# ScalarE copies the first expert's weights instead of GpSimd, with one table set for exponential and logarithm

**Profile.** The page is one execution under the profiler, slowest core; times in us unless marked ns, Lnnn a source line. Parts: engine busy times, 40 slices in busy tenths (PEclk is TensorE's granted clock), DMA queues, the critical chain, the costliest instruction groups (busy, mean ns, idle before and its releaser), DMA issues.

```text
span 1254.4 us, 22314 instructions
## 1 busy us (share of the span) xinstructions
PE 1211.0 (97%) x7266; PEld 1016.0 (81%) x7267; DVE 336.1 (27%) x514; ACT 350.1 (28%) x482; POOL 344.5 (27%) x344
## 2 busy tenths in 40 slices
PE   8995899999999999999999999989999999999998
PEld 7994678888888888888888888778888888888887
DVE  5777621111111111111111111134441413232120
ACT  3443033234342332433333324312121111111111
POOL 5449025134241340331523405232130201110000
PEclk8998699999999999999999999989999999999999
DMA  9995025223232241331423313232121111110001
GB/s 363 397 322 159 26 79 182 70 89 128 69 106 84 74 146 39 109 109 42 135 90 108 109 42 114 95 96 66 51 57 45 51 51 34 59 32 19 26 1 67
DMA packets 44483, 123.57 MB, mean 99 GB/s; under 512 B 5808, under 2 KB 5936, under 8 KB 44400
## 3 DMA queue, kind: packets, MB, share of 16 engines
q1 hardware_dynamic: 25056, 73.80, 17.6%
q0 software_dynamic: 8240, 27.01, 7.6%
q10 hardware_dynamic: 11136, 22.03, 4.6%
HBM read 96.34 MB, written 28.31 MB: 99 GB/s over the span
## 4 chain that ended last, share of the span: by engine, by line
PE 94%; DVE 2%; issue 1%; DMA 1%; ACT 1%; POOL 0%; SPq 0%; POOLq 0%; ACTq 0%; DVEq 0%
PE A_ps L1018 8%; PE A_ps L1020 8%; PE A_ps L1019 8%; PE H_ps L1018 8%; PE Y_ps L1018 8%; PE Y_ps L1020 8%; PE H_ps L1020 8%; PE H_ps L1019 8%; PE Y_ps L1019 8%; PE HT_ps L1049 4%; PE O_ps L961 2%; PE S_ps L937 2%; PE XG_ps L1027 2%; PE G_ps L976 1%; PE C_ps L1020 1%; PE X_ps L1020 1%
## 5 line engine op out<-in xcount | busy, mean ns | idle before, releaser
L388 POOL TENSOR_TENSOR wL<-raw,wH 128x1024 f32 (+1 forms) x72 | 171.8, 2404 | 248.8 <-ACT wH L561 247.3
L835 DVE TENSOR_TENSOR hTL<-HT_ps,hTH 128x1024 fp32r<-128x1024 f32 x55 | 67.3, 1224 | 566.1 <-ACT hTH L545 566.1
L1018 PE MATMUL A_ps<-x2TH,wH 128*128 128x512 f32 (+1 forms) x456 | 176.4, 387 | 1.4 <-DVE x2TL L861 1.4
L1020 PE MATMUL A_ps<-x2TH,wL 128*128 128x512 f32 (+1 forms) x456 | 174.3, 382 | 0.0
L1019 PE MATMUL A_ps<-x2TL,wH 128*128 128x512 f32 (+1 forms) x456 | 174.3, 382 | 0.0
L1018 PE MATMUL H_ps<-wH,xTH 128*128 x424 | 171.5, 404 | 1.3 <-issue 1.2
L1018 PE MATMUL Y_ps<-wH,hTH 128*128 x424 | 167.1, 394 | 2.6 <-DVE hTL L835 2.6
L1020 PE MATMUL Y_ps<-wH,hTL 128*128 x424 | 166.4, 392 | 0.0
L1020 PE MATMUL H_ps<-wH,xTL 128*128 x424 | 166.2, 392 | 0.0
L1019 PE MATMUL H_ps<-wL,xTH 128*128 x424 | 164.7, 389 | 0.0
L1019 PE MATMUL Y_ps<-wL,hTH 128*128 x424 | 164.5, 388 | 0.0
(11 more groups left out here) (185 smaller groups left out, 1465.2 us busy)
## 6 DMA issues: line engine op xcount, KB each, us to landing
raw<-weights SPq DMA_DIRECT2D x76, 512.0 KB, 3.7
y_rows<-ys ACTq DMA_DIRECT2D x53, 256.0 KB, 2.8
vS<-vW SPq DMA_DIRECT2D x24, 520.0 KB, 7.5
kS<-kW SPq DMA_DIRECT2D x24, 344.0 KB, 7.8
qs<-qT SPq DMA_DIRECT2D x24, 256.0 KB, 6.2
x_rows<-xa ACTq DMA_DIRECT2D x24, 256.0 KB, 5.8
out<-raw SPq DMA_DIRECT2D x24, 256.0 KB, 2.0
y_rows<-x_rows ACTq DMA_DIRECT2D x1, 1792.0 KB, 9.4
```

Source lines behind the costliest of these rows:

```text
L388: pool.tensor_tensor(wL[:, bass.ds(at, CH)], raw[j][:], wH[:, bass.ds(at, CH)].bitcast(F32), ALU.subtract).then_inc(w_split, 1)
L835: dve.tensor_tensor(hTL[:], HT_ps[:], hTH[:].bitcast(F32), ALU.subtract).then_inc(hTL_ready, 1)
L1018: mm(out_, xH, wH_, start=first, stop=False)
L1020: return mm(out_, xL, wH_, start=False, stop=last)
```

**Timings so far.**

| what | value |
|---|---|
| time, median of three runs (lowest, highest) | 1261.56 us (1257.05, 1261.84) |
| profiled execution, its own time | 1256.16 us |
| its span | 1254.4 us |
| TensorE busy | 1211.0 us (97%) |
| VectorE, ScalarE, GpSimd busy | 336.1, 350.1, 344.5 us |
| load of one piece, issue to landing | 3.7 us, 512 KB |
| 106 to 140 us: busy TensorE, VectorE, ScalarE, GpSimd | 14.34, 25.81, 5.13, 18.75 us |
| same stretch: mean granted TensorE clock | 0.70 of full speed |

**Computes.**

```python
# attention output, flattened: x is (3072, 512); 8 experts, F = 1024
logits = x @ w_gate
noise_scale = np.log1p(np.exp(x @ w_noise))
noisy_logits = logits + noise_scale * noise
top2 = np.argpartition(-noisy_logits, 2, axis=1)[:, :2]
top2_l = np.take_along_axis(noisy_logits, top2, axis=1)
top2_l = top2_l - top2_l.max(-1, keepdims=True)
top2_w = np.exp(top2_l)
top2_w /= top2_w.sum(-1, keepdims=True) + 1e-09
...
h = np.maximum(x[mask] @ w1[e], 0.0)
out[mask] += top2_w[mask, k, None] * (h @ w2[e])
# then: max(x @ u1, x @ u2, x @ u3) @ u_out
```

**Modification.** GpSimd no longer copies the pieces of the first expert; ScalarE does, two after the attention loop and ahead of the Exp, six after the Ln. ScalarE also asks for one table set, with exponential and logarithm in it, at the start of its stream.

```diff
--- before.py
+++ after.py
@@ -389,9 +389,6 @@
                                    ALU.subtract).then_inc(w_split, 1)
 
             for n in range(EC):
-                pool.wait_ge(w_landed[n % 2], 16 * (n // 2 + 1))
-                pool.tensor_scalar(wH[:, n * CH:(n + 1) * CH], raw[n % 2][:], 1.0, 0.0,
-                                   ALU.mult, ALU.add).then_inc(w_high, 1)
                 low_part(n, n % 2, n * CH)
 
 
@@ -487,6 +484,11 @@
                 act.wait_ge(normed, u + 1)
                 act.dma_start(x_dram[u * P:(u + 1) * P, :], xa[u % XB][:]).then_inc(x_stored[u % XB], 16)
 
+            def first_high(n):
+                act.wait_ge(w_landed[n % 2], 16 * (n // 2 + 1))
+                act.copy(wH[:, n * CH:(n + 1) * CH], raw[n % 2][:]).then_inc(w_high, 1)
+
+            act.preload_act_table_set("natural_log_exp_and_others")
             act.wait_ge(const_dve, 2)
             exps(0)
             for u in range(U + 1):
@@ -499,10 +501,14 @@
                     exps(u + 1)
 
 
+            first_high(0)
+            first_high(1)
             act.wait_ge(r_abs, 1)
             act.activation(R[3][:], R[2][:], ACT.Exp, scale=-1.0).then_inc(r_exp, 1)
             act.wait_ge(r_exp, 1)
             act.activation(R[4][:], R[3][:], ACT.Ln, bias=1.0).then_inc(r_ln, 1)
+            for n in range(2, EC):
+                first_high(n)
             act.wait_ge(r_diff, 1)
             act.activation(m_s[:, 5], m_s[:, 4], ACT.Exp).then_inc(r_a2, 1)
 
```

**Forecast.** The prediction took VectorE's serial routing chain, with ScalarE's Exp and Ln inside it, to bound the stretch from the last gate product to the token table. Plus 3.5, minus 4.8, plus 4.5: about 3 us slower, 1264.5 us, range 1258.5 to 1269.

**After the run.** About level: a run takes 0.22% more time than it did.

The changed kernel takes 1261.99 us (median of 20 runs, 1259.15 to 1265.01); over 20 runs the kernel before takes 1258.90 us (1256.81 to 1262.99). The ratio is 1.0022, with a 95% interval from 1.0013 to 1.0031: slower by about 3 us. Every ratio here is taken to executions of the kernel before that ran beside that kernel, so it is not the quotient of two medians printed in different places.

A forecast was written before the change was run, and what follows sets the result against it.

The forecast's parts named there:

- Absolute value and the sum after Ln: VectorE's routing chain: absolute value probably falls behind GpSimd's first subtraction (about 2 us), sum behind the second (about 1.5).
- Fewer stretches in the two picks of an expert per token: Routing picks: GpSimd waits for loads about a third of the time, so two or three stretches go, minus 3.5.
- Stretches after 128 us: Routing chain, running free there before: two to four stretches of 1 to 2 us, some on one-hot tables; plus 4.5.
- The table load: Between Exp and Ln, on the routing chain: one load of 1.28 us goes, minus 1.3.
- a way to a faster kernel: Routing: absolute value precedes first subtraction, later ones fall between VectorE's instructions; table load and freed picks win, 1257.5 us.

**Why the prediction was right in direction and wrong in its terms.**

The forecast was 1264.5 us, 2.9 us more than the 1261.56 us known then, and the range held the 1261.99 us that came. Of this the direction and the mechanism were foreseen, and the size was luck. Two steps failed. First, the stretches of VectorE's chain after 128 us were put at 4.5 us and cost 7.4, so the routing lost 6.5 us where about 3 were forecast. Second, the rest of the kernel was put at nothing, while 3.1 us came back where the last stage follows on the experts. The two misses cancel by chance. The forecast also rested on three runs of the kernel before, whose median lay 2.7 us above that of 20: against 1258.90 us, 1264.5 is 5.6 us more, and 3.1 us more came.

**The main cause.** GpSimd's subtractions hold VectorE's routing chain. Before, GpSimd began to copy and subtract at 96 us, was done at 126, and stretched six instructions of the chain by 6.4 us together, three with its copies and three with its subtractions. ScalarE can't copy before it leaves the attention loop at 112.6 us, so the subtractions run from 113.9 to 141.6 us, over the whole chain, and eight instructions lose 14.1 us (an equality product takes 2.06 us instead of 0.36, the sum of two masks 2.47 instead of 0.36, a cast of 48 numbers per partition 1.81 instead of 0.19). The chain is held 14.14 - 6.37 = 7.8 us longer than before, and a table load of 1.3 us between Exp and Ln is gone: the routing lost 6.5 us. With the subtractions cut to 16 columns and all else of the change kept, last gate product to token table takes 19.2 instead of 33.3 us and the kernel 1252.2 us (ratio to the kernel before 0.9936). The move alone, without the table set, takes 1261.36 us, ratio 1.0017, and 33.1 us there. The prediction had this mechanism: that the subtractions spread over the whole chain and hold VectorE.

The Trainium skill, "SBUF — State Buffer", section "Who interferes with whom", says that VectorE and GpSimd share one pair of ports to SBUF, held for a whole instruction, and that a VectorE instruction with two SBUF inputs, or a copy or cast in a two-port mode, contends with GpSimd, while a reduction doesn't. The trace agrees. In the kernel before, a sum with one operand in PSUM (`G_ps`) took 0.35 us and the maximum over the experts 0.62 us beside a GpSimd subtraction, while sums, casts and small products from SBUF were held:

```profile
116.41 2.35 POOL L388 TENSOR_TENSOR wL<-raw,wH 128x1024 fp32r<-128x1024 f32 x1 [0.18 <-POOL wH L393]
116.47 0.35 DVE L728 TENSOR_TENSOR R<-R,G_ps 128x192 f32<-128x192 f32 x1
116.85 0.62 DVE L738 TENSOR_REDUCE m_s<-R 128x24 f32<-128x192 f32 x1
```

**Absolute value and the sum after Ln, forecast plus 3.5.** 1.79 + 1.23 = 3.0 us. Nearly right.

**Fewer stretches in the two picks of an expert per token, forecast minus 3.5.** The picks lose 1.70 + 2.05 = 3.75 us to stretches instead of 1.11 + 0.86 + 1.49 + 0.71 + 1.49 = 5.66; with the product ahead of them, 0.71 us before and none now, that is minus 2.6. The forecast saving was 0.9 us too large.

**Stretches after 128 us, forecast plus 4.5.** This step failed by its size. Two to four stretches of 1 to 2 us were forecast. Four came, but they cost the chain 2.11 + 1.57 + 1.62 + 2.07 = 7.4 us (the second is held for 2.15 us, of which 0.58 would have gone by in waiting for other work anyway). An instruction that meets a subtraction at a random moment would on average wait for half of it; here each is held for most of the 2.35 us. GpSimd runs its subtractions in pairs without a gap, so that VectorE, let go at the end of the first, meets the second at once (137.51 and 139.36 us, one behind the other). None fell on the one-hot tables, where they were feared.

**The table load, forecast minus 1.3.** The load of 1.28 us does leave the chain, and the sum of the routing closes with it: 3.0 - 2.6 - 1.3 + 7.4 = 6.5 us. But it is no gain of its own, as the prediction took it where it named it as a way to a faster kernel. With the table set alone the kernel takes 1258.18 us, ratio 0.9995 (0.9982 to 1.0009), and the routing 27.06 us against 26.80. In the changed kernel, taking the table set out again moves the routing from 33.3 to 33.1 us: the load is back, and the sum after Ln takes 0.36 us instead of 1.59. So the load's minus 1.3 and the 1.2 us for the sum after Ln are one thing counted twice with opposite signs: what is gained between Exp and Ln is waited for at the end of the GpSimd instruction. Without long subtractions the load is worth 1.24 us (20.45 against 19.21).

On the load itself, the Trainium skill, "ScalarE: Activation LUTs", section "What ACT_TABLE_LOAD costs", gives about 1283 ns and some 1380 ns of draining for every switch. The load agrees at 1.28 us, but no such draining shows here: from the end of Exp to the start of Ln it is 1.32 us with the load and 0.04 us without. The measurement decides.

**What was not forecast: minus 3.1 us at the start of the last stage.** The prediction put nothing here. From the issue of the last store of expert rows to the last stage's first product it took 18.14 us before and 15.06 us after; 2.4 us of the gain is issue time of GpSimd before its first gather, 3.16 before and 0.79 after. That hangs on GpSimd's stream being eight instructions shorter: with eight one-column fills put where the copies had been, the stage took 17.87 us and the kernel 1264.83 us, ratio 1.0033 (1.0019 to 1.0047). In all six kernels with eight such instructions, copies or fills, the first gather came 5.8 to 6.0 us behind that store's issue, and 3.5 us in both without. The prediction took the move of eight copies as removing GpSimd's time, which was off the path, and did not ask what else the shorter stream moves.

Why a few instructions matter there was not tested. The page's queue of instructions (q14) in the stretch from 824 to 825 us of the kernel before, inside that issue time, and from 835 to 836 us of the changed one:

```profile
q14 instruction: 2, 0.02, 4.9%
```

```profile
q14 instruction: 1, 0.01, 2.1%
```

Two instruction packets move while GpSimd stands, and one in the changed kernel; over the whole of the two issue times, 3.16 and 0.79 us, the counts are the same. The Trainium skill, "Runtime: NRT & Kernel Launch", section "Instruction fetch mechanics", says that instructions are fetched in blocks and that a taken branch to a place that isn't in the window makes the engine wait for a fetch. That would fit, since GpSimd comes out of its loops and branches here; the packets aren't named by engine, so it stays open.

**What to carry to other kernels.**

Work that is off the critical path is not free for it: before moving it, lay it beside the chain that it can hold, and prefer a time when that chain reads PSUM or does nothing. A saving inside such a chain is lost where the next step waits for something else. And read the stages far from the change too, since a shorter stream can move a stall hundreds of microseconds later.

**What the runs showed of the hardware that was not expected.**

- Eight instructions more or fewer in GpSimd's stream, some 700 us earlier, move a stall before its gathers from 3.2 us to 0.8 us.
- A tile of 32 bytes per partition, put ahead of the others, came with an experts' stage 10 us longer (669.4 us against 657.9 to 659.5) with the same instructions: the kernel took 1274.92 us, ratio 1.0128. That the moved tiles are the cause follows from one pair of kernels, with the fills in a new tile and in an old one (659.3 us); which tile's place matters was not tested.
- VectorE instructions on very little data are held as long as large ones: one on 24 numbers per partition took 2.33 us beside a subtraction and 0.17 to 0.18 us alone.
